# ScalarE instead of GpSimd clears the second batch's side values, first masks ahead of the odd means, and both halves' exponentials of the first tile in a row

## The chip, the cores and the metric

The kernel runs on one core of a Trainium2 chip. Its time is device microseconds (us) for one execution of the whole program. A core has five engines that run their own instruction streams and wait for one another through semaphores: TensorE (PE, matmuls and transposes; its weight loads are listed as PEld), VectorE (DVE), ScalarE (ACT), GpSimd (POOL) and SyncE (SP, which here only issues DMAs).

## The reference

Three stages follow one another; the last two work on 1536 tokens of width 512.

```
# 1: block-summary attention, B=2, H=8, S=768, D=64, block=32, window=16
k_sum = k.reshape(B, H, S//32, 32, D).max(axis=3)          # 24 summary keys per head
v_sum = v.reshape(B, H, S//32, 32, D).mean(axis=3)         # 24 summary values per head
scores_l = scale * q @ k.T                                  # kept where |i - j| < 16, else -1e9
scores_s = scale * q @ k_sum.T + log(32)
a = softmax(concat([scores_l masked, scores_s], axis=-1))
x = a @ concat([v, v_sum], axis=2)                          # then heads side by side: 1536 x 512
# 2: top-1 mixture of 8 experts, 512 -> 1024 -> 512
logits = x @ w_gate + modality_bias[modality_id]; e = argmax(logits); gate = softmax(logits)[e]
x = gate * (relu(x @ w1[e]) @ w2[e])
# 3: MLP, 512 -> 2048 -> 512, with g = h * tanh(softplus(h))
out = g(x @ w_in) @ w_out
```

## The kernel before

**Tiling.** In the attention, 128 queries of one batch are a tile `i`; there are G = 12 tiles, T = 6 for each batch. Because the window is 16 wide, a tile needs only its own 128 keys, 16 keys of the tile after, 16 of the tile before, and the 24 summary keys: KEYS = 184 columns. The 8 heads of a tile are worked in two halves `kk` of four heads. `pT_main` holds the transposed probabilities of the tile's own 128 keys and `pT_side` those of the other 56.

**Side values.** `v_side` [128 partitions, 12 tiles, 4 pairs of heads, 128] holds, for every tile, the values that go with those 56 side columns. It is cleared first, since not all rows are written. The first batch's part (`v_side[:, 0:T]`, 3072 columns) is cleared by VectorE at the very start (L1033), the second batch's part (`v_side[:, T:G]`, 3072 columns) by GpSimd (L437). Then four DMAs per batch copy the neighbours' values in (`load_sides`, L263 and L265), and the means of the value blocks come from TensorE (`value_means`, L537) through PSUM bank 6: ScalarE writes the even heads (`keep_even_means`), VectorE the odd heads (`keep_odd_means`), both through line L233.

**Order.** Every engine's stream is written out by hand. The start runs like this:
- SP loads keys, the first queries, then the six value tiles of the first batch, then issues `load_sides(0)`.
- PE transposes keys (L520) and queries (L514, into bank 7), computes the means, then the scores of tile 0 in both halves (`score`, L559), then transposes the next tile's queries. Before tile 0's first step it waits for the side DMAs (`vside_loaded0`).
- GpSimd makes the constants, copies side keys, spreads the key sums (L418), clears the second batch's side values (L437), and then makes some constants for the router (L439 to L446).
- VectorE copies keys, takes maxima (L1045), builds the router's bias table in a chain of small instructions that each wait for the one before (`done`, L1110 to L1120), writes the odd means (L233), and then runs `masked(0, 0)` and `masked(0, 1)`: the scaled, masked scores of a half and their extreme (L1062).
- ScalarE copies keys, `keep_q(0)` (queries from bank 7 to SBUF, L842), the even means, `exponents(0, 0)` (four exponentials, L851), `keep_q(1)`.

A tile's step on PE is: `turn_probs(i, 0)` (transposes L569, L574), `score(i+1, 0)`, `weigh_values(i, 0)` (L585 with `pT_main`, L590 with `pT_side`), `turn_probs(i, 1)`, `score(i+1, 1)`, a query transpose, the router's logits of the tile before, `weigh_values(i, 1)`. ScalarE's part is `keep_main` (bank 4 to `pT_main`, L857) and `exponents`; VectorE's is `keep_side` (L1069 to L1076), `masked` and `finish_x`.

After the attention the router's numbers are worked out, rows are scattered by expert, and the experts and the MLP run; the change touches nothing there.

Of the kernel before, what the change touches and what calls it, by code (L numbers as in the profile page):

```python
# [14 lines left out]
ACT = mybir.ActivationFunctionType  # L15
AX = mybir.AxisListType
P = 128
# [19 lines left out]
def bass_block_summary_attention__top1_moe__mish_mlp_kernel(  # L37
# [17 lines left out]
    T = S // P  # L55
    G = B * T
    NSUM = S // BLOCK
    SPT = P // BLOCK
    NPAIR = H // 2
# [26 lines left out]
    with ExitStack() as ctx:  # L86
        def sb(name, shape, dt=F32, c=ctx):
            return c.enter_context(nc.sbuf_tensor(name, shape, dt))

        def sem(name):  # L90
            return ctx.enter_context(nc.semaphore(name))
# [5 lines left out]
        twos = sb("twos", [P, 1])  # L97
# [14 lines left out]
        def sa(name, shape, dt=F32):  # L112
            return sb(name, shape, dt, first)
# [5 lines left out]
        v_side = sa("v_side", [P, G, NPAIR, P])  # L119
# [93 lines left out]
        s = {n: sem(n) for n in names}  # L213
# [15 lines left out]
        def keep_means(copy, odd, b, at):  # L229

            r0 = odd * HALF + 2 * WINDOW
            src = bank[r0:r0 + NSUM, at, :].rearrange("p (c n) -> p c n", c=NPAIR)[:, :, odd * D:(odd + 1) * D]
            return copy(v_side[r0:r0 + NSUM, b * T:(b + 1) * T, :, odd * D:(odd + 1) * D],  # L233
                        src.unsqueeze(1).broadcast_to([NSUM, T, NPAIR, D]))
# [130 lines left out]
        def _(pool):  # L365
            g = nc.gpsimd
# [48 lines left out]
            def spread_sums(b):  # L415

                pool.wait_ge(s["sums_made"], (b + 1) * KB)
                g.tensor_copy(keysT[:, :, 1 + b * T:1 + (b + 1) * T, SUM:KEYS],  # L418
                              sums[:, :, b * NSUM:(b + 1) * NSUM].unsqueeze(2).broadcast_to([P, NPAIR, T, NSUM])
                              ).then_inc(s["sums_spread"], 1)  # L420
# [13 lines left out]
            for m in range(KB):  # L434
                sides(m)
            spread_sums(0)
            g.memset(v_side[:, T:G], 0.0).then_inc(s["side_zeroed1"], 1)  # L437

            g.memset(before_f[:, :], 1.0).then_inc(s["before_made"], 1)  # L439
            g.memset(ones[:, :], 1.0).then_inc(s["before_made"], 1)  # L440
            g.memset(zrow[:, :], 0.0).then_inc(s["zrow_zeroed"], 1)
# [373 lines left out]
        def _(act):  # L815
            a = nc.scalar
# [7 lines left out]
            def keep_even_keys(m, at):  # L824
                act.wait_ge(s["kT_even_psum"], m + 1)
                for two in range(2):
                    keep_keys(a.copy, 0, two, m, at).then_inc(s["kT_copied"], 1)
# [4 lines left out]
            def keep_even_means(b, at):  # L832
                act.wait_ge(s["vsum_psum"], b + 1)
                act.wait_ge(s[f"side_zeroed{b}"], 1)
                keep_means(a.copy, 0, b, at).then_inc(s["vsum_copied"], 1)

            def keep_q(i):
                act.wait_ge(s["qT_psum"], i + 1)
                if not isinstance(i, int) or i > 0:

                    act.wait_ge(s["scores_psum"], 2 * i)
                a.copy(qT[:, :, :], bank[:, 7, :].rearrange("p (c n) -> p c n", n=P)).then_inc(s["qT_copied"], 1)  # L842

            def exponents(i, kk):
                act.wait_ge(s["scores_made"], 2 * i + kk + 1)
                if not isinstance(i, int) or i > 0:

                    act.wait_ge(s["inv_made"], 2 * (2 * i + kk) - 3)
                    act.wait_ge(s["pT_side_psum"], 2 * i + kk - 1)
                for hh in range(HG):  # L850
                    last = a.activation(probs[:, kk, hh * KEYS:(hh + 1) * KEYS], scores[:, kk, hh, :], ACT.Exp, scale=-1.0, bias=neg_max[:, kk, hh:hh + 1],  # L851
                                        accum_out=p_sum[:, kk, hh:hh + 1])
                last.then_inc(s["exp_made"], 1)

            def keep_main(i, kk):
                act.wait_ge(s["pT_main_psum"], 2 * i + kk + 1)
                a.copy(pT_main[:, :, :], bank[:, 4, :].rearrange("p (h n) -> p h n", n=P)).then_inc(s["pT_main_copied"], 1)  # L857

            def keep_xT(i):
                act.wait_ge(s["xT_psum"], i + 1)  # L860
                a.copy(xT_tile[:, :, :], bank[:, 7, :].rearrange("p (c n) -> p c n", n=P)).then_inc(s["xT_copied"], 1)

            keep_q(0)
            keep_even_means(0, 6)
            exponents(0, 0)
            keep_q(1)

            def tile_step(i, is_first=False, more=2, m=None):
                keep_main(i, 0)
                exponents(i, 1)  # L870
                if not is_first:
                    keep_xT(i - 1)
                keep_main(i, 1)
                if m is not None:

                    keep_even_keys(m, 7)
                    keep_q(i + 2)
                if more >= 1:
                    exponents(i + 1, 0)
                if m is None and more >= 2:  # L880
                    keep_q(i + 2)

            tile_step(0, is_first=True)
            for i in range(1, KB + 1):
                tile_step(i, m=KB + i - 1)
            tile_step(KB + 1)
            keep_even_means(1, 7)
            with act.Fori(T - 1, G - 2) as i:
# [139 lines left out]
        def _(dve):  # L1028
# [26 lines left out]
            def masked(i, kk, t):  # L1055
                dve.wait_ge(s["scores_psum"], 2 * i + kk + 1)
                if i > 0:

                    dve.wait_ge(s["exp_made"], 2 * i + kk - 1)
                for hh in range(HG):  # L1060

                    last = d.tensor_tensor_reduce(out=scores[:, kk, hh, :], in0=bank[:, 2 * kk + hh % 2, hh // 2 * KEYS:(hh // 2 + 1) * KEYS],  # L1062
                                                  in1=mask[:, t, :], scale=-SCALE, scalar=LARGE, op0=ALU.add, op1=ALU.min,
                                                  accum_out=neg_max[:, kk, hh:hh + 1])
                last.then_inc(s["scores_made"], 1)
# [36 lines left out]
            def keep_odd_means(b, at):  # L1102
                dve.wait_ge(s["vsum_psum"], b + 1)
                dve.wait_ge(s[f"side_zeroed{b}"], 1)
                keep_means(d.tensor_copy, 1, b, at).then_inc(s["vsum_copied_dve"], 1)
# [13 lines left out]
            dve.wait_ge(s["gate_cleared"], 1)  # L1119
            done(d.tensor_copy(tab[:, 0], tab_i[:, :, :]))  # L1120

            keep_odd_means(0, 6)
            dve.wait_ge(s["masks_made"], 8)
            masked(0, 0, FIRST)
            masked(0, 1, FIRST)

            def tile_step(i, t_next, is_first=False, more=True, m=None):
# [249 lines left out]
```

## Time and profile before

| | |
|---|---|
| time, median of 3 runs | 626.32 us (625.83 to 627.98) |
| the profiled execution | 626.27 us |
| its span, first to last instruction | 623.5 us |
| outside the span | 626.27 - 623.5 = 2.77 us |
| mean granted TensorE clock | 0.958 of full |
| busy: PE, DVE, ACT, POOL | 562.8, 417.4, 286.6, 59.4 us |

The profile is that of one execution. A row of its timeline gives the start (us from the span's start), the duration, the engine, the line of the kernel, the operation, the tile written and read with their shapes, and in brackets how long the engine had been idle before and what released it. Several like instructions in a row are merged (x4: four of them). The attention's start, which the change touches, is the first 42 us or so of the span.

### The profile page before, as it was taken

The page shows a single profiled execution, that of the slowest core. Times are in us where ns is not written, and L with a number is a line of the kernel's source. Part 1 is how long each engine was busy: PE and PEld are TensorE (multiplying, and loading weights), DVE is VectorE, ACT ScalarE, POOL GpSimd, SP SyncE. Part 2 cuts the span into 40 slices and gives each one's busy share as a digit, 9 for nine tenths or more (in the row PEclk, how much of TensorE's full clock was granted, in tenths as well). Part 3 has the DMA queues.
Part 4 walks back from the last instruction along what each step waited for, and adds up shares of the span by engine and source line. Part 5 has one row for each costly group of instructions (what it writes and reads, how often), then busy time and mean ns, then how long its engine had stood idle before and what let it go on. Part 6 is the DMA issues. An engine that isn't in the chain of part 4 may idle for free.

```text
span 623.5 us, 9329 instructions
## 1 busy us (share of the span) xinstructions
PE 562.8 (90%) x2941; PEld 463.7 (74%) x2942; DVE 417.4 (67%) x855; ACT 286.6 (46%) x581; POOL 59.4 (10%) x90
## 2 busy tenths in 40 slices
PE   5799999980198999899999989999999999999995
PEld 4488878970177888688888767777778888888884
DVE  6758656646565233832233789999988888887883
ACT  3366656652265123622123666555544444544441
POOL 4201100005511000200000000000020000200002
PEclk9889999995589999899999999999999999999998
DMA  9834201304699000010000223220010000000001
GB/s 195 182 64 94 53 18 35 103 2 151 266 331 396 22 17 20 14 34 17 17 17 20 83 67 103 92 77 0 2 68 1 2 0 0 34 34 0 0 0 67
DMA packets 57659, 42.00 MB, mean 67 GB/s; under 512 B 33056, under 2 KB 47392, under 8 KB 57632
## 3 DMA queue, kind: packets, MB, share of 16 engines
q1 hardware_dynamic: 51328, 31.35, 18.0%
q0 software_dynamic: 1920, 6.32, 2.6%
q10 hardware_dynamic: 4384, 4.00, 2.5%
q8 instruction: 14, 0.23, 0.2%
q14 instruction: 13, 0.11, 0.1%
HBM read 38.62 MB, written 6.58 MB: 72 GB/s over the span
## 4 chain that ended last, share of the span: by engine, by line
PE 64%; DVE 16%; ACT 6%; issue 5%; DMA 4%; SPq 2%; POOL 1%; DVEq 0%; POOLq 0%; ACTq 0%
PE bank L783 14%; PE bank L769 13%; PE bank L749 10%; PE bank L729 9%; PE bank L514 6%; PE bank L585 3%; DVE w_split_all L1298 2%; PE bank L559 2%; ACT act_l L978 2%; DVE act_r L1285 2%; PE bank L590 2%; DVE g_split L1311 2%; DVE act_e L1279 2%; ACT act_l L980 2%; PE bank L604 2%
## 5 line engine op out<-in xcount | busy, mean ns | idle before, releaser
L783 PE MATMUL bank<-w_split_all,g_split 128*128 128x512 f32 x564 | 137.4, 393 | 3.8 <-ACT g_split L988 2.2
L769 PE MATMUL bank<-yT,w_split_all 128*128 (+1 forms) x576 | 138.5, 390 | 0.8 <-DVE w_split_all L1298 0.8
L783 PEld LDWEIGHTS bank<-w_split_all,g_split 128*128 128x128 f32 x564 | 104.7, 188 | 30.5 <-ACT g_split L988 6.8
L769 PEld LDWEIGHTS bank<-yT,w_split_all 128*128 128x128 f32 x576 | 108.0, 188 | 23.7 <-issue 1.2
L729 PE MATMUL bank<-e_split,xT_slot 128*128 128x512 f32 x312 | 76.1, 400 | 1.7 <-ACT xT_slot L919 0.9
L749 PE MATMUL bank<-e_split,hT_slot 128*128 128x512 f32 x312 | 74.3, 394 | 0.0
L1229 DVE TENSOR_SCALAR h_slot<-bank 128x512 f32<-128x512 f32 x26 | 17.7, 689 | 81.0 <-PE bank L729 81.0
L729 PEld LDWEIGHTS bank<-e_split,xT_slot 128*128 128x128 f32 x312 | 60.2, 194 | 15.6 <-ACT e_split L944 1.6
L978 ACT ACTIVATE act_l<-act_e,twos 128x512 f32<-128x512 f32 x48 | 34.8, 725 | 73.4 <-DVE act_e L1279 73.4
L749 PEld LDWEIGHTS bank<-e_split,hT_slot 128*128 128x128 f32 x312 | 57.6, 188 | 11.5
L972 ACT ACTIVATE act_e<-bank 128x512 f32<-128x512 f32 x48 | 28.6, 596 | 46.5 <-PE bank L769 46.5
L1251 DVE TENSOR_TENSOR e_split<-e_raw,e_split 128x1024 fp32r<-128x1024 f32 x25 | 36.0, 1472 | 14.4 <-ACT e_split L944 14.0
L485 POOL DMA_INDIRECT out_dram<-w_raw,token_now x12 | 12.4, 1036 | 343.6 <-DVE w_raw L1318 273.6
L851 ACT ACTIVATE probs<-scores,neg_max 128x184 f32<-128x184 f32 x96 | 41.8, 441 | 3.1 <-DVE neg_max L1062 3.1
L938 ACT CAST hT_slot<-bank 128x512 fp32r<-128x512 f32 x26 | 15.3, 587 | 58.5 <-PE bank L514 58.2
L1285 DVE SCALAR_TENSOR_TENSOR act_r<-act_e,act_l 128x512 f32<-128x512 f32 x48 | 33.2, 692 | 8.7 <-ACT act_l L980 2.7
L944 ACT CAST e_split<-e_raw 128x1024 fp32r<-128x1024 f32 x28 | 28.3, 1049 | 22.2 <-DMA e_raw<-in_moe_w_dram 20.5
L1277 DVE TENSOR_SCALAR act_e<-act_e 128x512 f32<-128x512 f32 x48 | 20.7, 432 | 21.9 <-ACT act_e L972 21.9
L1279 DVE SCALAR_TENSOR_TENSOR act_e<-act_e 128x512 f32<-128x512 f32 x48 | 33.3, 693 | 1.6
L1288 DVE SCALAR_TENSOR_TENSOR act_r<-act_r,act_l 128x512 f32<-128x512 f32 x48 | 33.2, 692 | 1.6
L1306 DVE SCALAR_TENSOR_TENSOR act_g<-act_e,bank 128x512 f32<-128x512 f32 x48 | 33.0, 688 | 1.7
L1311 DVE TENSOR_TENSOR g_split<-act_g,g_split 128x512 fp32r<-128x512 f32 x48 | 32.8, 684 | 0.7 <-ACT g_split L988 0.7
(162 smaller groups left out, 743.0 us busy)
## 6 DMA issues: line engine op xcount, KB each, us to landing
e_raw<-in_moe_w_dram SPq DMA_DIRECT2D x32, 512.0 KB
w_raw<-in_moe_w_in_dram SPq DMA_DIRECT2D x16, 256.0 KB, 2.9
w_raw<-in_moe_w_out_dram SPq DMA_DIRECT2D x16, 256.0 KB, 3.1
x_slot<-sorted_rows ACTq DMA_DIRECT2D x15, 258.0 KB, 2.7
k_raw<-in_k_dram SPq DMA_DIRECT2D x6, 512.0 KB, 6.4
q_raw<-in_q_dram SPq DMA_DIRECT2D x12, 256.0 KB, 3.1
v_tile<-in_v_dram SPq DMA_DIRECT2D x12, 256.0 KB, 4.8
v_side<-v_tile SPq DMA_DIRECT2D x8, 80.0 KB, 3.0
```

The costliest lines, as they stand in the source:

```text
L514: last = pe.transpose(dst[:, c * P:(c + 1) * P], src[:, c * P:(c + 1) * P], ident[:, :])
L729: last = pe.matmul(bank[:, H0 + n, :], xT_slot[:, xp, c, :], e_split[:, 0, wp, c * F + n * 512:c * F + (n + 1) * 512], start=(c == 0 and k ...
L749: last = pe.matmul(bank[:, YB, :], hT_slot[:, hp, c, :], e_split[:, 1, wp, c * DM:(c + 1) * DM], start=(n == 0 and k == 0 and c == 0), sto ...
L769: last = pe.matmul(bank[:, HIDDEN_BANKS[f % 4], :], w_split(f)[:, wp, 0, c * P:(c + 1) * P], yT[:, yp, c, bass.ds(b * TB, TB)], start=(c = ...
L783: last = pe.matmul(bank[:, OUT0 + t, :], g_split[:, f % 2, gp, t * P:(t + 1) * P], w_split(f)[:, wp, 1, :], start=(f == 0 and gp == 0 and ...
L851: last = a.activation(probs[:, kk, hh * KEYS:(hh + 1) * KEYS], scores[:, kk, hh, :], ACT.Exp, scale=-1.0, bias=neg_max[:, kk, hh:hh + 1], ...
L978: a.activation(act_l[:, :], act_e[:, f % 2, :], ACT.Ln, bias=twos[:, :]).then_inc(s["act_step"], 1)
L1251: d.tensor_tensor(e_split[:, p // 4, 1, cols], e_raw[:, p, :], e_split[:, p // 4, 0, cols].bitcast(F32), ALU.subtract).then_inc(s["e_lo"], 1)
L1279: d.scalar_tensor_tensor(out=e, in0=e, scalar=2.0, in1=e, op0=ALU.add, op1=ALU.mult).then_inc(s["g_step"], 1)
L1285: d.scalar_tensor_tensor(out=act_r[:, :], in0=act_e[:, f % 2, :], scalar=2.0, in1=act_l[:, :], op0=ALU.add, op1=ALU.mult).then_inc(s["g_st ...
L1288: d.scalar_tensor_tensor(out=act_r[:, :], in0=act_r[:, :], scalar=-2.0, in1=act_l[:, :], op0=ALU.add, op1=ALU.mult).then_inc(s["g_step"], 1)
L1311: d.tensor_tensor(g_split[:, f % 2, 1, :], act_g[:, :], g_split[:, f % 2, 0, :].bitcast(F32), ALU.subtract).then_inc(s["g_lo"], 1)
```

## The change

GpSimd no longer clears the second batch's side values; ScalarE does, right after `keep_q(0)`, by an activation with function Copy and scale 0 whose input is one column of the constant `twos`, read 3072 times. VectorE computes the masked scores of tile 0's first half before it writes the odd means, not after. ScalarE copies the second tile's queries (`keep_q(1)`) before tile 0's exponentials, not after the first half of them, and runs the exponentials of both halves one after the other; in tile 0's step the second half's exponentials drop out.

```diff
@@ gpsimd
             spread_sums(0)
-            g.memset(v_side[:, T:G], 0.0).then_inc(s["side_zeroed1"], 1)
-
             g.memset(before_f[:, :], 1.0).then_inc(s["before_made"], 1)
@@ scalar
             keep_q(0)
+            act.wait_ge(s["twos_made"], 1)
+            a.activation(v_side[:, T:G].rearrange("p g c n -> p (g c n)"), twos[:, 0:1].broadcast_to([P, T * NPAIR * P]), ACT.Copy,
+                         scale=0.0).then_inc(s["side_zeroed1"], 1)
             keep_even_means(0, 6)
+            keep_q(1)
             exponents(0, 0)
-            keep_q(1)
+            exponents(0, 1)
 
             def tile_step(i, is_first=False, more=2, m=None):
                 keep_main(i, 0)
-                exponents(i, 1)
                 if not is_first:
+                    exponents(i, 1)
                     keep_xT(i - 1)
@@ vector
-            keep_odd_means(0, 6)
             dve.wait_ge(s["masks_made"], 8)
             masked(0, 0, FIRST)
+            keep_odd_means(0, 6)
             masked(0, 1, FIRST)
```

ScalarE's stream from the first batch's keys to tile 1, before the change (a row is line, operation, tile written from tiles read, shape, and how many in a row):

```order
L227 COPY keysT<-bank 64x4x2x64 x6
L842 COPY qT<-bank 128x512
L233 COPY v_side<-bank 24x24x64
L851 ACTIVATE probs,p_sum<-scores,neg_max 128x184 x4
L842 COPY qT<-bank 128x512
L857 COPY pT_main<-bank 128x512
L851 ACTIVATE probs,p_sum<-scores,neg_max 128x184 x4
L857 COPY pT_main<-bank 128x512
```

The same stretch of ScalarE's stream after the change; line numbers are two lower there up to the clear:

```order
L227 COPY keysT<-bank 64x4x2x64 x6
L840 COPY qT<-bank 128x512
L863 ACTIVATE v_side<-twos 128x3072
L233 COPY v_side<-bank 24x24x64
L840 COPY qT<-bank 128x512
L849 ACTIVATE probs,p_sum<-scores,neg_max 128x184 x8
L855 COPY pT_main<-bank 128x512 x2
```

The clear stands between the first queries and the even means, the second query copy stands ahead of all eight exponentials, and both copies of `pT_main` come after them.

VectorE's stream from the end of the router's bias table into tile 0, before the change (the two kinds of L1062 row are the masked scores of one head and the read-out of their extreme):

```order
L1118 MEMSET cnt 128x80
L1120 CAST tab<-tab_i 128x168
L233 COPY v_side<-bank 24x24x64
L1062 ISA scores,neg_max<-bank,mask 128x184
L1062 ISA neg_max 128x1
```

The same place after the change, with the first half's four heads written out:

```order
L1120 MEMSET cnt 128x80
L1122 CAST tab<-tab_i 128x168
L1064 ISA scores,neg_max<-bank,mask 128x184
L1064 ISA neg_max 128x1
L1064 ISA scores,neg_max<-bank,mask 128x184
L1064 ISA neg_max 128x1
L1064 ISA scores,neg_max<-bank,mask 128x184
L1064 ISA neg_max 128x1
L1064 ISA scores,neg_max<-bank,mask 128x184
L1064 ISA neg_max 128x1
L233 COPY v_side<-bank 24x24x64
L1064 ISA scores,neg_max<-bank,mask 128x184
```

The copy of the odd means has moved behind the first half's four masks and stands ahead of the second half's.

## Rows read from the trace of the kernel before

**Rows 1.** Head of the page: the span and its instructions.
```profile
span 623.5 us, 9329 instructions
```

**Rows 2.** Chain that ended last, 14 to 40 us: start, duration, what.
```profile
24.76 1.49 ACT probs L851 x7
...
26.39 1.08 PE bank L569 x4
```

**Rows 3.** Timeline of VectorE: start, duration, instruction, idle time before and releaser.
```profile
15.85 0.17 DVE L1110 CAST id_f<-ids 128x12 f32<-128x12 int32 x1
16.05 3.38 DVE L1111 TENSOR_SCALAR id_f<-id_f 128x12 f32<-128x12 f32 x1
...
21.41 1.76 DVE L233 COPY v_side<-bank 24x1536 f32<-24x1536 f32 x1
23.21 0.35 DVE L1062 CUSTOM_DVE_ANT_0 scores<-bank,mask 128x184 f32<-128x184 f32 x1
```

**Rows 4.** Timeline of GpSimd around the clear.
```profile
15.99 0.67 POOL L418 COPY keysT<-sums 128x576 f32<-128x576 f32 x1 [0.84 <-DVE sums L1045]
16.60 2.66 POOL L437 MEMSET v_side<- 128x3072 f32 x1
```

**Rows 5.** Timeline of PE: scores of tile 0, the pause, tiles 0 and 1.
```profile
19.76 1.52 PE L559 MATMUL bank<-keysT,qT 64*128 64x184 f32 x16
21.20 0.66 PE L514 MATMUL bank<-ident,q_raw 128*128 128x128 f32 x4
26.39 1.08 PE L569 MATMUL bank<-ident,probs 128*128 128x128 f32 x4 [4.53 <-ACT probs L851]
...
29.79 1.97 PE L585 MATMUL bank<-v_tile,pT_main 128*128 128x64 f32 x8
...
37.48 0.60 PE L569 MATMUL bank<-ident,probs 128*128 128x128 f32 x4
...
39.27 1.10 PE L585 MATMUL bank<-v_tile,pT_main 128*128 128x64 f32 x8
```

**Rows 6.** Timeline of ScalarE up to tile 0's second half.
```profile
13.13 0.59 ACT L842 COPY qT<-bank 128x512 f32<-128x512 f32 x1 [0.44 <-PE bank L514]
19.86 1.43 ACT L233 COPY v_side<-bank 24x1536 f32<-24x1536 f32 x1 [6.15 <-PE bank L537]
24.41 0.45 ACT L851 ACTIVATE probs<-scores,neg_max 128x184 f32<-128x184 f32 x1 [3.12 <-DVE neg_max L1062]
...
27.51 0.59 ACT L857 COPY pT_main<-bank 128x512 f32<-128x512 f32 x1 [0.65 <-PE bank L569]
27.99 0.45 ACT L851 ACTIVATE probs<-scores,neg_max 128x184 f32<-128x184 f32 x1
```

**Rows 7.** The last side DMA's issue on SP, then the landing of all four.
```profile
20.85 0.69 SPq L265 DMA_DIRECT2D v_side<-v_tile  x1
DMA to landing us min/median/max: 2.9/3.0/3.1
```

**Rows 8.** ScalarE's groups by shape, 150 to 200 us: count, busy us, mean ns.
```profile
L944 ACT CAST e_split<-e_raw 128x1024 fp32r<-128x1024 f32 x16 | 16.7, 1049 | 20.5 <-DMA e_raw<-in_moe_w_dram 20.5
```

**Rows 9.** Stretches: length, busy PE, PEld, DVE, ACT, POOL, granted clock, DMA, GB/s.
```profile
21.86:25.11 3.25, 0.00 (x1) 0.00 (x0) 3.22 (x16) 0.70 (x3) 0.00 (x0) 1.00 0.85 176
25.11:35.35 10.24, 8.96 (x42) 7.60 (x44) 3.79 (x20) 5.78 (x23) 0.00 (x0) 0.50 0.53 140
35.36:42.02 6.66, 6.66 (x60) 5.97 (x59) 4.27 (x23) 4.13 (x16) 0.62 (x1) 1.00 0.57 119
260.63:264.04 3.41, 3.19 (x15) 3.19 (x16) 1.80 (x4) 1.17 (x2) 0.00 (x0) 0.50 0.00 0
358.23:364.00 5.77, 3.57 (x15) 2.92 (x16) 4.03 (x6) 3.56 (x6) 0.00 (x0) 1.00 0.00 1
```

**Rows 10.** Timeline of PE after two later pauses.
```profile
260.85 1.11 PE L514 MATMUL bank<-ident,h_slot 128*128 128x128 f32 x4 [3.06 <-DVE h_slot L1229]
...
360.43 1.89 PE L783 MATMUL bank<-w_split_all,g_split 128*128 128x512 f32 x7 [2.20 <-ACT g_split L988]
```

## The prediction

> **What bounds the kernel now.** I read the page's head first for the span, 623.5 us [rows 1], then the chain that ended last, then the timeline of each engine over the first 42 us, and last the granted clock by stretches.
>
> The chain of that stretch runs through VectorE, ScalarE and PE in turn. TensorE has the scores of tile 0 and the next queries done at 21.20 + 0.66 = 21.86 and then stands still for 4.53 us, until ScalarE's first four exponentials end [rows 2, 5]. ScalarE waits 3.12 us for the first masks [rows 6]. VectorE makes those late for two reasons [rows 3]. A 12-column instruction, L1111, takes 3.38 us where its neighbour of the same width takes 0.17; and the odd means, 1.76 us, stand ahead of the masks. L1111 starts at 16.05 and ends at 19.43; GpSimd's copy L418 and its clear of 3072 columns run from 15.99 to 19.26 [rows 4]. L1111 ends 0.17 us after the clear, which is its own duration, so I read it as held up by GpSimd; this nearness is why the rival in which something else holds it gets little.
>
> The pause has a second price. The clock was full until 25.11, then 0.50 (1.2 GHz) until 35.35, and full again (2.4 GHz) after it [rows 9]. In those 10.24 us PE was busy for 8.96, without a hole after 26.39. The same piece of work, first transposes to first weighted values, takes 29.79 - 26.39 = 3.40 us there and 39.27 - 37.48 = 1.79 at full clock [rows 5]. So a microsecond at the low level is worth 1.79/3.40 = 0.53 at the high one.
>
> **The change part by part.**
>
> *GpSimd's clear goes.* 2.66 us of GpSimd are free and nothing waits for it there. L1111 then takes between 0.17 us and what it took: VectorE reaches its next work at 21.41 - 3.38 + 0.17 = 18.2 at the earliest and at 21.41 at the latest. If L418 still holds L1111 until 16.66, it is 18.8. I take 18.8; every value up to 20.6 gives the same sum, since the scores are not there before.
>
> The Trainium skill (SBUF — State Buffer, "Who interferes with whom") says that a VectorE instruction in a two-port mode and a GpSimd instruction exclude each other for the latter's whole length. By it L1111 would still be held by L418 and perhaps by short clears behind it, so that 18.2 is not to be had; the sum would be the same, since 18.8 is early enough. The trace agrees in that L1111 ran free only when the clear was over.
>
> *The clear on ScalarE* has no row. From 1049 ns for 1024 columns [rows 8], 3 x 1.05 = 3.15 us; from 1.43 us for 1536 columns [rows 6], 2.9 us. It starts at 13.72, behind the first queries, and ScalarE then has 6.15 us in which it waits for the means until 19.86 [rows 6]. So it ends near 16.9 and costs nothing; without that cover it would cost up to 3.15. Behind it are queued the even means, which others need only when tile 0's values are weighed. What waits for the second batch's side values gets them earlier or later in that hole, long before the second batch.
>
> *Masks ahead of the odd means.* The first half's scores are ready halfway through the sixteen score instructions, between 19.76 + 0.76 = 20.52 and 21.28; I take 20.6, as the second half follows without a hole [rows 5]. From the first mask to ScalarE's first exponential it was 24.41 - 23.21 = 1.20 [rows 3, 6]: masks ready at 21.8. The odd means follow (21.41 to 23.21 was 1.80) until 23.6, and the second half's masks until 24.8.
>
> *Query copy first, then both halves' exponentials.* The copy waits for the transposed queries at 21.86, starts at 21.90, and the next ScalarE instruction can start 0.48 later, as at 27.51 and 27.99 [rows 6]: 22.38, against 21.8 from the masks. So the copy, which before was behind the exponentials, now decides by 0.6 us. From first exponential to PE's transposes it was 26.39 - 24.41 = 1.98 [rows 5, 6]: PE resumes at 24.36. It also needs the side values, issued at 20.85 and landed within 3.1 us, 23.95 [rows 7]; that wait is late next and caps this gain at 2.44. **The first term is 26.39 - 24.36 = 2.03 us.**
>
> The second half's exponentials wait for their masks until 24.8, take 1.84 (24.41 to 26.25 [rows 2, 6]) and end at 26.64. Now `pT_main`'s first copy is queued behind them; it ends at 26.64 + 0.59 = 27.23. PE, moved by 2.03 alone, wants it at 29.79 - 2.03 = 27.76, so this added wait is covered by 0.5 us. But if the clock falls at 25.11 as before, PE runs 0.75 us at full clock first, worth 0.75 x 3.40/1.79 = 1.42 of low-level time, 0.67 ahead, and would want it at 27.09. It gets it at 27.23: 29.79 - 27.23 = 2.56. **The second term is 0.5 us.** The next piece has its exponentials, now early, so nothing holds it.
>
> From there on I find no wait that is fixed in time: the DMAs of the later tiles are issued by semaphores that come earlier too. Sum: 626.27 - 2.03 - 0.5 = **623.7**, against the profiled execution, which is 0.05 below the median. If the clock comes back at the same moment, 35.36, and not at the same place in the work, 2.5 us more of work run low and 2.5 x 0.47 = 1.2 is given back: 624.9. If it comes back 3 us sooner, 3 x 0.47 = 1.4 is gained: 622.3.
>
> **The rivals.**
>
> *The clock does not fall.* The pause shrinks from 4.53 to 24.36 - 21.86 = 2.5 us, and PE is at work again before 25.11. For it: after a pause of 2.20 us at 358 to 360 us the clock stayed full. Against it: in the pause of 3.06 us before 260.85 it was down by 260.63, after 2.8 us [rows 9, 10]. 2.5 lies between. Then 8.96 us of PE work take 8.96 x 0.53 = 4.72, a gain of 4.24, less the wait for `pT_main` (PE would want it at 24.36 + 1.79 = 26.15 and gets it at 27.23, 1.08): 626.27 - 2.03 - 4.24 + 1.08 = **621.1**. The Trainium skill (TensorE: Matmul & The Clock Gate, "Why this matters for your kernels") asks for short pauses between bursts of matmuls for this reason; by that rule this rival, not my forecast, is what shortening the pause buys. No row here shows a 2.5 us pause.
>
> *VectorE stays held* by something other than the clear: masks start at 21.41, are done at 22.61, PE resumes at 24.59: gain 1.80, **624.5**. So most of the gain hangs on the two moves, not on the clear.
>
> *The gain is used up later*, in the routing or the experts, by a transfer or a clock that comes as it came: **626**. For it: 600 us follow. Against it: the chain in the first 42 us ends in no load.
>
> *Slower: the low clock lasts longer.* Place: tile 0's step, where PE now has a hole for `pT_main`, and where before it had none. Each microsecond more at the low level costs 0.47; 5.3 us more use up 2.5. If the low stretch comes twice, 10.24 us more [rows 9], it is 4.8 - 2.5 = 2.3 slower: **628.6**. Against it: PE is busy nearly all of that stretch, and it was enough before.
>
> **How the numbers follow.** Forecast (clock falls, 622.3 to 624.9) 0.45; clock stays 0.32; VectorE held 0.07; used up later 0.10; slower 0.06. A measurement of this kernel tells about 0.3% from no change, 1.9 us: faster means under 624.4, slower over 628.2. Faster: 0.32, plus 0.36 of the forecast's 0.45, plus 0.02 of the held case, 0.70. Slower 0.06. The rest, 0.24, is no change. The range, 620.6 to 625.8, takes in the clock that stays and the bounds above, and leaves out the slower case and half of the gain used up.
>
> **What would show each step.** L1113 (the L1111 of before) under 1 us; ScalarE's clear near 3 us, ended by 17; the first mask at 20.6, ahead of the odd means; the query copy at 21.9; the first exponential at 22.4; PE's pause ended at 24.4 by ScalarE, not by the side DMA; `pT_main` copied near 27.2. The clock over 25 to 35 us tells the forecast from its main rival. The forecast is wrong if PE resumes after 25.5, if the clear reaches past 19.8, or if the lead at 40 us is not there at 600.

## The result

The changed kernel takes 623.38 us in the median (620.73 to 625.18, 9 runs) beside 626.32 (623.96 to 629.29, 9 runs) for the kernel before: a ratio of 0.9939, 95% interval 0.9914 to 0.9964 (the two medians alone would give 0.9953, inside it). In a later comparison (e11 below) it was 0.9928 (0.9904 to 0.9953). Its profiled execution took 620.88 us, 5.39 less than the profiled one of before, while the medians are 2.94 apart: the profiled one of before lies at its median, that of the change is the second fastest of its nine.

**The profile after.** The head of the page, beside 623.5 us [rows 1]:

```profile
span 619.1 us, 9329 instructions
```

PE's timeline from the scores of tile 0 (start, duration, instruction, idle time before and what ended it):

```profile
19.69 1.52 PE L557 MATMUL bank<-keysT,qT 64*128 64x184 f32 x16
21.13 0.66 PE L512 MATMUL bank<-ident,q_raw 128*128 128x128 f32 x4
24.29 1.09 PE L567 MATMUL bank<-ident,probs 128*128 128x128 f32 x4 [2.50 <-ACT probs L849]
...
27.65 1.10 PE L583 MATMUL bank<-v_tile,pT_main 128*128 128x64 f32 x8
```

The pause is 2.50 us where it was 4.53 [rows 5], and ScalarE's exponentials still end it. GpSimd, then VectorE, in the same stretch:

```profile
16.03 0.67 POOL L418 COPY keysT<-sums 128x576 f32<-128x576 f32 x1 [0.84 <-DVE sums L1047]
16.64 0.20 POOL L437 MEMSET before_f<- 128x128 f32 x1
16.78 0.20 POOL L438 MEMSET ones<- 128x128 bf16 x1
16.93 0.53 POOL L439 MEMSET zrow<- 128x516 f32 x1
```

```profile
16.08 1.40 DVE L1113 TENSOR_SCALAR id_f<-id_f 128x12 f32<-128x12 f32 x1
...
20.77 0.35 DVE L1064 CUSTOM_DVE_ANT_0 scores<-bank,mask 128x184 f32<-128x184 f32 x1 [1.40 <-PE bank L557]
...
21.97 1.76 DVE L233 COPY v_side<-bank 24x1536 f32<-24x1536 f32 x1
```

The 12-column instruction takes 1.40 us instead of 3.38 [rows 3]. It ends at 17.48, and the last of GpSimd's clears (`zrow`) at 17.46: it is still held, but VectorE is done with the table at 19.38 and then waits 1.40 us for the scores, so that costs nothing. ScalarE:

```profile
13.54 2.77 ACT L863 ACTIVATE v_side<-twos 128x3072 f32<-128x3072 f32 x1
19.79 1.43 ACT L233 COPY v_side<-bank 24x1536 f32<-24x1536 f32 x1 [3.49 <-PE bank L535]
21.83 0.58 ACT L840 COPY qT<-bank 128x512 f32<-128x512 f32 x1 [0.61 <-PE bank L512]
22.31 0.45 ACT L849 ACTIVATE probs<-scores,neg_max 128x184 f32<-128x184 f32 x1
...
26.70 0.56 ACT L855 COPY pT_main<-bank 128x512 f32<-128x512 f32 x1
```

The clear takes 2.77 us and leaves 3.49 us of its hole unused. And the clock (length, busy PE, PEld, DVE, ACT, POOL, granted clock, DMA share, GB/s):

```profile
21.79:24.14 2.35, 0.01 (x1) 0.00 (x0) 2.29 (x6) 2.31 (x9) 0.00 (x0) 1.00 0.79 157
24.14:27.55 3.41, 3.26 (x16) 2.53 (x16) 1.88 (x10) 2.31 (x10) 0.00 (x0) 0.50 1.11 294
27.55:35.00 7.45, 7.45 (x66) 6.54 (x65) 5.42 (x28) 4.43 (x16) 0.61 (x1) 1.00 0.66 157
```

It fell at 24.14, 0.15 us before PE resumed, and was back 3.41 us later, where before it stayed low for 10.24 [rows 9].

**Where the 4.4 us of span came from.** The start of the same instruction in both traces, in us:

| | before | after | lead |
|---|---|---|---|
| PE resumes (L569, L567) | 26.39 | 24.29 | 2.10 |
| tile 0's `x_tile` | 37.68 | 32.92 | 4.76 |
| last tile's `x_tile` | 137.59 | 132.81 | 4.78 |
| router's exponential | 142.83 | 139.34 | 3.49 |
| first expert slot, `xT_slot` | 168.73 | 165.76 | 2.97 |
| first exponential of the MLP | 348.54 | 344.18 | 4.36 |
| end of the span | 623.48 | 619.10 | 4.38 |

The lead is made in tile 0, stays the same through the eleven tiles behind it, and then moves twice by more than 1 us far from the change. The first time is at the end of the attention. Of the kernel after, the stretch from 133.37 us and one that is read further down; then, of the kernel before, the same place in two stretches:

```profile
133.37:139.30 5.93, 3.17 (x16) 2.73 (x17) 1.84 (x8) 0.58 (x1) 0.61 (x1) 0.50 0.02 3
...
257.00:262.00 5.00, 3.98 (x26) 3.60 (x27) 3.96 (x7) 2.34 (x5) 0.41 (x1) 1.00 0.00 0
```

```profile
133.37:137.50 4.13, 4.13 (x37) 3.85 (x35) 1.35 (x5) 1.65 (x6) 0.00 (x0) 1.00 0.00 0
137.50:141.16 3.66, 1.70 (x13) 1.39 (x12) 0.93 (x3) 0.59 (x1) 0.62 (x1) 1.00 0.02 4
```

After, the last transposes and the router's logits run at half clock; before, they ran at full. The second time is the pause near 255 to 260 us, in which the clock fell before (0.50 from 260.63 [rows 9], after 3.06 us of pause [rows 10]) and not after (1.00 from 257 to 262), with a pause of about the same length:

```profile
258.02 0.66 PE L512 MATMUL bank<-ident,h_slot 128*128 128x128 f32 x4 [3.05 <-DVE h_slot L1231]
```

So the lead of one execution over another moves by 1 to 2 us with the clock that each of them met. The times of one kernel are spread widely (4.45 us over nine executions of the change, 5.33 over nine of the kernel before, 3.4 to 7.4 in the experiments), and the verdicts below go by ratios.

### The profile page after: what moved, and what is told of

Read it like the earlier page. It is cut to its first block, busy times and chain, and to the rows that moved or that the text cites. A ratio compares the mean times of both kernels' runs of the same rounds, so it can differ in the third digit from the quotient of the medians.

```text
span 619.1 us, 9329 instructions
## 1 busy us (share of the span) xinstructions
PE 559.1 (90%) x2941; PEld 460.1 (74%) x2942; DVE 415.5 (67%) x855; ACT 289.2 (47%) x582; POOL 56.9 (9%) x89
## 4 chain that ended last, share of the span: by engine, by line
PE 64%; DVE 14%; ACT 6%; issue 5%; DMA 4%; SPq 4%; POOL 1%; DVEq 0%; POOLq 0%; ACTq 0%
PE bank L781 14%; PE bank L767 13%; PE bank L747 10%; PE bank L727 9%; PE bank L512 5%; PE bank L583 3%; DVE w_split_all L1300 2%; PE bank L557 2%; ACT act_l L980 2%; DVE act_r L1287 2%; DVE g_split L1313 2%; DVE act_e L1281 2%; PE bank L588 2%; ACT act_l L982 2%; PE bank L602 2%
## 5 line engine op out<-in xcount | busy, mean ns | idle before, releaser
L1279 DVE TENSOR_SCALAR act_e<-act_e 128x512 f32<-128x512 f32 x48 | 20.7, 432 | 21.9 <-ACT act_e L974 21.9
```

## The experiments

All were built from the kernel before or the changed one by the edit that is shown. The table gives the time and, from the one profiled execution of each, where PE resumed, how long its clock was low between 15 and 40 us, and when tile 0's `x_tile` was made.

| | median us (runs) | ratio to before, 95% | resumes | low clock | tile 0's x |
|---|---|---|---|---|---|
| before | | | 26.39 | 10.24 | 37.68 |
| the change | 623.38 (9) | 0.9939 (0.9914 to 0.9964) | 24.29 | 3.41 | 32.92 |
| e1 clear only | 622.38 (11) | 0.9951 (0.9929 to 0.9973) | 24.95 | 10.2 | 36.57 |
| e2 masks only | 623.24 (12) | 0.9965 (0.9940 to 0.9990) | 24.68 | none | 31.77 |
| e3 exponentials only | 626.16 (12) | 0.9994 (0.9977 to 1.0011) | 27.02 | 10.2 | 38.16 |
| e4 clear and masks | 621.13 (7) | 0.9930 (0.9900 to 0.9959) | 24.04 | none | 31.12 |
| e5 before, pause filled | 620.76 (6) | 0.9922 (0.9891 to 0.9952) | 26.59 | none | 33.67 |
| e6 the change, pause filled | 621.84 (12) | 0.9929 (0.9905 to 0.9953) | 24.24 | 3.4 | 34.23 |
| e7 masks and exponentials | 624.69 (12) | 0.9970 (0.9945 to 0.9994) | 24.84 | 6.8 | 35.42 |
| e8 clear, masks, filled | 620.21 (6) | 0.9918 (0.9887 to 0.9948) | 23.97 | none | 31.05 |
| e9 = e6, `pT_main` first | 619.86 (6) | 0.9898 (0.9856 to 0.9939) | 24.25 | none | 31.34 |
| e10 = e4 again | 621.62 (10) | 0.9909 (0.9881 to 0.9937) | 23.98 | 6.8 | 34.24 |
| e11 the change again | 621.86 (12) | 0.9928 (0.9904 to 0.9953) | 24.40 | none | 32.76 |

Medians of before: 626.11 for e1 to e4, 625.53 for e5 to e8, 627.19 for e9 to e11.

The spans of the thirteen traces lie between 617.0 us (e9) and 623.8 (e3). From tile 0's `x_tile` to the end of the span all of them take 584.8 (e11) to 588.4 us (e8). So in these traces what is won up to tile 0's x is still there at the end, give or take 2 us; the two longest rests, 588.4 in e8 and 587.7 in e7, belong to the only two whose clock was also at 0.50 near 360 us (357 to 359 in e8, 360 to 363 in e7).

**e1, the clear alone.**

```diff
-            g.memset(v_side[:, T:G], 0.0).then_inc(s["side_zeroed1"], 1)     # gpsimd
+            a.activation(v_side[:, T:G]..., twos..., ACT.Copy, scale=0.0)    # scalar, behind keep_q(0)
```

> The kernel before with the first part of the change alone: ScalarE clears the second batch's side values, GpSimd doesn't; VectorE's and ScalarE's order else as before. Theory (the gain is the moment at which PE resumes after its pause, and each part acts only through it): VectorE is done with the router's table near 19.4 us, the odd means run from 19.9 to 21.6, first mask at 21.65, first exponential at 22.85, PE resumes at 24.8 instead of 26.4: 1.6 us, plus whatever clock that buys; 622.5 to 625 us. Rival (the clear is the whole of it): the same gain as the full change, PE resumes at 24.3, 623.4. Rival (the clear did nothing, VectorE was held by something else): L1111 keeps over 3 us, 626.3.

PE resumed at 24.95, 1.44 earlier, as by the theory. VectorE's held instruction and PE's first transposes:

```profile
16.15 1.40 DVE L1112 TENSOR_SCALAR id_f<-id_f 128x12 f32<-128x12 f32 x1
```

```profile
24.95 1.09 PE L567 MATMUL bank<-ident,probs 128*128 128x128 f32 x4 [3.02 <-ACT probs L849]
```

So the clear did hold VectorE; both rivals are out for the moment of resuming. In time the first is not: by the intervals e1 is not told from the change. Of its eleven times seven are 621.1 to 623.1 and four 625.2 to 626.3, the profiled one among the latter. The granted clock, averaged over the execution, was 0.960 to 0.968 in the seven and 0.954 to 0.958 in the four: the two groups differ in the clock.

**e2, the masks alone.**

```diff
-            keep_odd_means(0, 6)
             dve.wait_ge(s["masks_made"], 8)
             masked(0, 0, FIRST)
+            keep_odd_means(0, 6)
```

> The kernel before with the second part alone: the first half's masks ahead of the odd means on VectorE; GpSimd still clears. Theory (PE's moment of resuming): VectorE still comes free at 21.4, first mask at 21.4, first exponential at 22.6, PE resumes at 24.6: 1.8 us and the clock's part; 622.5 to 625. Rival (the clear is the whole of it): no gain, 626.3.

It resumed at 24.68, with VectorE still held for 3.38 us. This one move gives 1.71 of the 2.10 us of earlier start; e7 below has both moves. In the profiled execution, the fastest of twelve that reach up to 627.77, the clock stayed full:

```profile
24.68 0.63 PE L569 MATMUL bank<-ident,probs 128*128 128x128 f32 x4 [2.82 <-ACT probs L851]
```

```profile
15.00:35.00 20.00, 16.88 (x119) 11.98 (x119) 17.70 (x67) 11.27 (x38) 5.44 (x10) 1.00 0.91 188
```

**e3, the exponentials alone.**

```diff
+            keep_q(1)
             exponents(0, 0)
-            keep_q(1)
+            exponents(0, 1)          # and no longer in tile 0's step
```

> The kernel before with the third part alone: ScalarE copies the second tile's queries first and runs both halves' exponentials in a row. Theory (PE's moment of resuming): the first masks still end at 24.4, PE resumes at 26.4, pT_main is copied near 28.7 where PE wants it at 29.8: no change, 626.3 within 1.5. Rival (exponentials in a row bring the second half forward and so gain): PE's second transposes start earlier than 32.5 and 1 us or more is gained. Rival (they hold pT_main back): PE waits for it, slower by up to 1 us.

No change, as expected. PE resumed 0.63 later than in the trace of before because in this execution VectorE was held for 4.00 us, past `zrow`, which ran from 19.55 to 20.08:

```profile
16.11 4.00 DVE L1112 TENSOR_SCALAR id_f<-id_f 128x12 f32<-128x12 f32 x1
```

**e4, the first two parts.** The edits of e1 and e2.

> The changed kernel without its third part: clear on ScalarE, masks ahead of the odd means, ScalarE's exponentials and query copy in the order of before. Theory (PE's moment of resuming): first exponential at 21.9, not held by the query copy; PE resumes at 23.9, when the side DMAs have landed, so a pause of about 2.1 us; pT_main is copied right after its transposes and PE never waits for it: 0.3 to 0.5 us better than the full change where the clock is the same, and oftener at full clock, 621 to 623. Rival (the row of exponentials is what gives the gain): slower than the full change by 1 us or more, 624.5 or over.

PE resumed at 24.04, close to the 23.9 expected; the exponentials ended its pause, not the side DMAs:

```profile
24.04 0.63 PE L567 MATMUL bank<-ident,probs 128*128 128x128 f32 x4 [2.17 <-ACT probs L849]
```

```profile
15.00:35.00 20.00, 17.51 (x125) 12.61 (x125) 15.38 (x67) 11.96 (x40) 3.10 (x9) 1.00 0.90 189
```

The median was what the theory gave (the times reach from 619.17 to 626.47). Whether the third part costs is not shown by it, since the intervals of e4 and the change overlap; e10 and e11 put the two side by side.

**e5, the pause of before filled.**

```diff
             transpose_q(1)
+            for _ in range(5):
+                pe.matmul(bank[:, PM, :], ident[:, :], v_tile[:, 0, :], start=True, stop=True)
             pe.wait_ge(s["small_loaded"], 32)
```

> The kernel before with five matmuls of 128 by 512 added on TensorE in its pause ahead of tile 0, about 0.86 us each, into the bank that the next transposes overwrite; nothing else differs. Theory (most of the pause's price is the clock that falls in it): PE resumes at 26.4 as before, the clock stays full from 15 to 130 us, tile 0's x is made near 33.4 instead of 37.7: 4.2 us, 621 to 623. Rival (the gain is in the earlier start alone): no gain, 626.1. Rival (the clock comes from other things): it falls all the same, 626.1.

PE resumed no earlier, 26.59, and the kernel was faster all the same, ratio 0.9922 (each of the five matmuls stands in the trace as two rows):

```profile
21.69 4.46 PE L619 MATMUL bank<-v_tile,ident 128*128 128x512 f32 x10
26.59 0.63 PE L569 MATMUL bank<-ident,probs 128*128 128x128 f32 x4 [0.44 <-ACT probs L853]
```

```profile
15.00:35.00 20.00, 19.34 (x113) 12.07 (x114) 16.09 (x57) 9.84 (x32) 5.52 (x10) 1.00 0.78 167
```

The clock stayed full and tile 0's x came 4.01 us earlier (4.2 expected). By the intervals, keeping the full clock alone (0.9891 to 0.9952) is not told from the whole change (0.9914 to 0.9964).

**e6, the pause of the changed kernel filled.** Two such matmuls instead of five.

> The changed kernel with two matmuls of 128 by 512 added in its pause (1.7 of 2.4 us). Theory (the spread of the changed kernel is the clock that falls in some executions and not in others): the clock stays full from 15 to 130 us, PE waits about 1 us for pT_main, tile 0's x near 32.1; 620 to 622, with a smaller spread than without them. Rival (the pause was already short enough): same median and spread as the changed kernel, 623.4.

Half right. In the trace the fall in the pause was gone, but PE ran into a second hole, and the clock fell 1.2 us behind it:

```profile
21.58 1.88 PE L617 MATMUL bank<-v_tile,ident 128*128 128x512 f32 x4
24.24 0.63 PE L567 MATMUL bank<-ident,probs 128*128 128x128 f32 x4 [0.78 <-ACT probs L851]
...
27.36 1.08 PE L583 MATMUL bank<-v_tile,pT_main 128*128 128x64 f32 x8 [1.24 <-ACT pT_main L857]
```

```profile
15.00:28.59 13.59, 11.51 (x61) 6.36 (x60) 10.68 (x42) 7.30 (x20) 2.21 (x8) 1.00 0.95 195
28.61:32.01 3.40, 3.40 (x19) 2.79 (x18) 0.83 (x2) 1.98 (x8) 0.00 (x0) 0.50 0.36 90
```

At full clock PE wants `pT_main` before ScalarE, which is at the second half's exponentials, copies it. That the hole is what made the clock fall is not shown: e11 below has the same hole and kept the full clock. The spread was 4.3 us (619.27 to 623.55), against 4.5 for the change: hardly smaller, and the ratio, 0.9929, lies between the two of the change (0.9939, 0.9928). In time the rival held.

**e7, masks and exponentials without the clear.** The edits of e2 and e3.

> Second and third parts without the first: masks ahead of the odd means, query copy first and exponentials in a row, the clear still on GpSimd. Theory (PE's moment of resuming): VectorE free at 21.4, first exponential at 22.6, PE resumes at 24.6, 0.3 us later than with the full change; 622 to 625, about as the full change. Rival (the clear carries the gain): 626.1.

PE resumed at 24.84 (24.6 expected), 624.69 us. The clock fell behind that, and PE waited 0.50 us for `pT_main` here as well:

```profile
24.84 0.63 PE L569 MATMUL bank<-ident,probs 128*128 128x128 f32 x4 [2.73 <-ACT probs L851]
...
28.30 1.94 PE L585 MATMUL bank<-v_tile,pT_main 128*128 128x64 f32 x8 [0.50 <-ACT pT_main L857]
```

```profile
25.39:32.20 6.81, 6.31 (x31) 5.36 (x30) 2.95 (x18) 2.42 (x10) 0.00 (x0) 0.50 0.80 207
```

**e8, clear, masks and a filled pause**: e4 with two matmuls as in e6.

> Clear on ScalarE and masks first, without the row of exponentials, and two matmuls of 128 by 512 in the pause that is left. Theory: PE resumes at 24.0, when the side DMAs have landed, clock full from 15 to 130 us in every execution, tile 0's x near 31.1; 619 to 621.5, better than the full change by 2 us or more and with a smaller spread. Rival (the pause of 2.1 us was already short enough): as without the two matmuls, 621.1 with the same spread.

PE's moment, the clock near tile 0 and x came as expected, and so did the median; the spread is still 3.5 us. By the intervals it is not shown to differ from e4 (0.9887 to 0.9948 and 0.9900 to 0.9959) or from the change, so the 2 us over the change that the theory gave are not shown. Its x comes 2.62 us ahead of e5's, the medians are 0.55 apart: how much of an earlier start is left at full clock is open, with six runs of each.

**e9, the row of exponentials taken apart**: e6 with the second half's exponentials behind the first copy of `pT_main` again.

```diff
             exponents(0, 0)
-            exponents(0, 1)
             def tile_step(i, ...):
                 keep_main(i, 0)
+                exponents(i, 1)
                 if not is_first:
-                    exponents(i, 1)
```

> The changed kernel with the two matmuls in the pause, and with the second half's exponentials back behind the first copy of pT_main; the query copy stays in front. Theory (the row of exponentials makes PE wait for pT_main, and that second hole lets the clock fall once more): pT_main is copied near 25.2 instead of 26.7, PE weighs values at 26.1 instead of 27.4, the clock stays full from 15 to 130 us, tile 0's x near 31.3 instead of 34.2; 619.5 to 621.5. Rival (the row costs nothing): x near 34, as with the row, 621.8.

The hole was gone, the clock stayed full, and x came at 31.34:

```profile
24.25 0.63 PE L567 MATMUL bank<-ident,probs 128*128 128x128 f32 x4 [0.78 <-ACT probs L851]
...
26.07 1.10 PE L583 MATMUL bank<-v_tile,pT_main 128*128 128x64 f32 x8
```

```profile
15.00:35.00 20.00, 18.98 (x126) 13.03 (x127) 15.94 (x67) 12.00 (x39) 2.98 (x9) 1.00 0.91 189
```

The row of exponentials is the cause of the second hole, since nothing else differs from e6. In time e9 has the lowest ratio of all, 0.9898, below e6's 0.9929, but the two intervals overlap.

**e10 and e11, without the third part and with it, on the same chip.** e4 and the change, unedited.

> Clear on ScalarE and masks first without the row of exponentials, once more, beside the full change on the same chip. Theory (the third part costs): faster than the full change by 1 us or more in the median, 621 to 622.5. Rival (the third part is neutral or gains): same as the full change within 0.5 us or slower.

> The changed kernel itself, as the partner of the run without the third part. Theory: 623 to 624, between the kernel before and the version without the third part; PE resumes at 24.3 and waits for nothing but pT_main. Rival (the third part is neutral): as the version without it.

621.62 and 621.86: within 0.5 us, as the rival had it; e11 was faster than the 623 to 624 expected. The third part neither costs nor gains a time that these runs can show. The two kernels had changed places as to the clock: e4's profiled execution was at full clock, e10's was not; the change's was low for 3.41 us, e11's was not at all.

```profile
23.98 0.63 PE L567 MATMUL bank<-ident,probs 128*128 128x128 f32 x4 [2.15 <-ACT probs L849]
```

```profile
24.93:31.73 6.80, 6.80 (x34) 5.86 (x34) 2.96 (x18) 3.44 (x15) 0.00 (x0) 0.50 0.83 214
```

```profile
24.40 0.63 PE L567 MATMUL bank<-ident,probs 128*128 128x128 f32 x4 [2.50 <-ACT probs L849]
...
27.52 1.08 PE L583 MATMUL bank<-v_tile,pT_main 128*128 128x64 f32 x8 [1.24 <-ACT pT_main L855]
```

```profile
15.00:35.00 20.00, 15.95 (x111) 10.98 (x110) 14.91 (x60) 11.18 (x38) 2.91 (x9) 1.00 0.85 179
```

The first two are e10 (clear and masks), the last two e11 (the change): behind a pause of 2.15 us the clock fell (0.95 us after PE had resumed), behind one of 2.50 us, with the hole of 1.24 us on top, it did not.

## Why the prediction was right, and where it was not

**The first term, 2.03 us, held.** PE resumed at 24.29, forecast 24.36. Each step of it came out: first mask 20.77 (20.6), query copy 21.83 (21.9), first exponential 22.31 (22.38). The parts also act as worked out: e1 and e2 show that either of the first two gives 1.4 to 1.7 us alone, and e3 that the third gives none. The rival in which VectorE stays held would have been a gain as well: e7 is that case, with PE back at 24.84 against 24.59 and a median of 624.69 against 624.5.

**The clear on ScalarE** cost nothing, as forecast; 2.77 us, below the lower of the two bounds, 2.9. Both bounds scaled the whole time of a shorter instruction by its columns.

**GpSimd's hold on VectorE** was mis-sized. Under 1 us was forecast for L1113, 1.40 measured; VectorE was free at 19.38, not 18.8. It had to be before 20.6 only, so the sum was not touched. In e4, e8 and e10 the same instruction took 0.93, 0.93 and 0.64.

**The wait for `pT_main`** came at the forecast time: copied by 27.26 (27.23). It bound PE only when the clock was full (1.24 us in e6 and e11, 1.08 forecast for the rival) or fell only after PE had resumed (0.50 in e7); in the profiled execution of the change PE came at 27.65, after it.

**The clock, the second term, is where the reasoning failed.** The prediction took the fall at 25.11 as a moment that the changed kernel meets again, or does not, and gave the two cases 0.45 and 0.32. The runs show that neither is a property of the kernel: the moment differs from execution to execution (24.14, 24.45, 24.93, 25.11, 25.39 and 25.44 us in six traces), and so does the length of the low stretch, 3.4, 6.8 or 10.2 us. With the pause at 2.15 to 2.82 us, the clock fell in three traces (the change, e7, e10) and not in three (e2, e4, e11), of the same kernels in two cases. The lead at tile 0's x in the profiled execution was 4.76 us, not 2.5; in e11 against the same trace of before 37.68 - 32.76 = 4.92, the rival's case, for which 5.2 was forecast. Before against the change, the second term, set at 0.5, measured 4.76 - 2.10 = 2.66. The median, 623.38, lies near the forecast 623.7 because it is one over both cases and over later clock falls, not because each execution does what the sum says: that agreement is luck. As a ratio the forecast is 623.7/626.27 = 0.9959, inside the first interval but above the second (0.9904 to 0.9953); the rival's 621.1, 0.9917, is inside both.

**Used up later** was seen in part: 1.8 us of the lead were lost between 132 and 166 us and 1.4 won back by 344, both within one pair of executions. Over all thirteen traces, what is won up to tile 0's x is still there at the end, give or take 2 us. The rival in which the low clock lasts longer was not seen in any of the traces that have the moves; the slowest executions of e2 (627.8) and e4 (626.5) have no trace.

## What to carry to other kernels

A pause of TensorE costs its own length and, in some executions, a stretch at half clock behind it; here the second (4.0 us in e5's trace) was worth more than the 2.1 us by which the change shortened the first. Where PE must wait and its next output bank is idle, a few matmuls into that bank can be tried before any reordering. When a row of work on one engine is pulled forward, look for the short copy that ends up behind it: here `pT_main` waited behind four exponentials, and PE for it once the clock was full.

## What the runs showed of the hardware

- An instruction of VectorE held by GpSimd is not always let in at the first chance: with the same GpSimd stream it took 0.64 us in e10, where it ended with `spread_sums`' copy (L418), 0.93 in e4 and e8, and 1.40 in e1, e6, e9, e11 and the change, where it ended with the third clear behind that copy; with the long clear it took 3.38, once 3.53 (e7) and once 4.00 (e3). The Trainium skill (SBUF — State Buffer, "Who interferes with whom") says that a VectorE instruction in a two-port mode and a GpSimd instruction exclude each other, and that the one that comes second is fully blocked until the first is done. Whether this instruction runs in that mode is not shown. The traces agree in that it was held, and show beyond it that VectorE's instruction can stay held from one instruction of GpSimd to the next, over a different number of them in different executions.
- A ScalarE activation that reads one column 3072 times took 2.77 us, 0.90 ns per column, while 1024 columns from 1024 took 1.05 us [rows 8], 1.02 ns per column. If the two kinds of instruction cost alike, an estimate from these two numbers is 0.84 ns per column and 0.19 us besides.
- A pause of 3.05 us kept the full clock in one execution and one of 3.06 us lost it in another, at the same place in the program.
